# Wider products in a chunked recurrence, key loads between block copies, and a reordered first chunk

### What does this kernel compute?

```python
# stage 1, per token t
y[t] = q[t] @ state
state = state + beta[t] * outer(k_n[t], v[t] - k_n[t] @ state)   # k_n = k / |k|
# stage 2: each row goes to its best expert of 8 (384 -> 1024 -> 384)
out[row] = gate_w * sigmoid_gate * (relu(x @ w1[e]) @ w2[e])
# stage 3: all 4 experts, weighted by given shares
out = sum(p[:, e] * (relu(x @ w1[e]) @ w2[e]) for e in range(4))
```

### What does the change do?

The products of the two inverse levels write 64 columns in place of 32, taking in the operand of the next head too; the next head's product then overwrites the second half, so only the last head's is 32 wide. `predict`, `solve`, `advance` and `read_out` write 64 columns in place of 48, each head with its own stretch of 64 columns in the bank; the last head of each half stays 48 wide. VectorE and ScalarE read 48 columns of each 64. SyncE's loop issues the loads of the keys (`load_kt`, `load_k`) between the copies of Gram blocks, two blocks at a time. In the first chunk the loads of the first keys, the first scalings, the loads of chunks 3 and 4 and VectorE's work are put in another order.

```diff
--- before.py
+++ after.py
@@ -440,9 +440,9 @@
                     first_down(2 * i)
                     first_down(2 * i + 1)
 
-            def blocks_written(n):
+            def blocks_written(n, first, last):
                 sp.wait_ge(r_ok, 2 * n + 2)
-                for u in range(NU // 2 if n < 2 else 0, NU):
+                for u in range(first, last):
                     rows, cols = slice(BS * u, BS * u + BS), slice(BS * (u % 4), BS * (u % 4) + BS)
                     sp.dma_start(gram_blocks[n % 2, u].rearrange("h j i -> j h i"), R[rows, n % NR, :, cols])\
                       .then_inc(gram_out[n % 2], 16)
@@ -468,15 +468,15 @@
             load_kt(0, 0)
             load_kt(0, 1)
             sp.dma_start(beta_sb[:], beta.rearrange("p (c h) -> p c h", h=NPAIR)).then_inc(beta_in, 16)
-            sp.wait_ge(k_in[0], 32)
+            sp.wait_ge(kt_in[0], 32)
             load_kt(1, 0)
             load_kt(1, 1)
             sp.dma_start(const_sb[:], const).then_inc(const_in, 16)
-            blocks_written(0)
+            blocks_written(0, NU // 2, NU)
             blocks_out(0)
             load_kt(2, 0)
             load_kt(2, 1)
-            blocks_written(1)
+            blocks_written(1, NU // 2, NU)
             load_q(1, 0)
             load_q(1, 1)
             blocks_out(1)
@@ -490,15 +490,15 @@
             sp.dma_start(wg[:], gates).then_inc(wg_in, 16)
             load_q(2, 0)
             load_q(2, 1)
-            blocks_in(1)
-            blocks_written(2)
             load_k(3, 0)
             load_k(3, 1)
-            blocks_out(2)
+            blocks_in(1)
             load_kt(4, 0)
             load_kt(4, 1)
+            blocks_written(2, 0, NU)
             load_q(3, 0)
             load_q(3, 1)
+            blocks_out(2)
             load_vt(1, 0)
             load_vt(1, 1)
             load_padding()
@@ -509,12 +509,20 @@
                     load_w1(sp, 1)
                 expert_ahead(c, 0)
                 if c + 3 < NC:
-                    blocks_written(c + 3)
-                    blocks_out(c + 3)
+                    blocks_written(c + 3, 0, 2)
                 if c + 5 < NC:
                     load_kt(c + 5, 0)
+                if c + 3 < NC:
+                    blocks_written(c + 3, 2, 4)
+                if c + 5 < NC:
+                    load_kt(c + 5, 1)
+                if c + 3 < NC:
+                    blocks_written(c + 3, 4, 6)
                 if c + 4 < NC:
                     load_k(c + 4, 0)
+                if c + 3 < NC:
+                    blocks_written(c + 3, 6, NU)
+                    blocks_out(c + 3)
                 sp.wait_ge(read_mm, 2 * c + 1)
                 expert_ahead(c, 1)
                 if c + 1 < NC:
@@ -527,8 +535,6 @@
                 front_rows(c - 2)
                 sp.wait_ge(read_mm, 2 * c + 2)
                 expert_ahead(c, 3)
-                if c + 5 < NC:
-                    load_kt(c + 5, 1)
                 if c + 2 < NC:
                     blocks_in(c + 2)
                 if c + 1 < NC:
@@ -789,6 +795,17 @@
                         last = mul(bank[1][half_rows(a), CH * (h % NH):CH * (h % NH) + CH], kq_h[:, 0], kq_h[:, 1])
                 last.then_inc(p_mm, 1)
 
+            def with_next(h):
+                return slice(h, min(h + 2, NPAIR))
+
+            def two_heads(tile, a, h, x0, x1):
+                return tile[half_rows(a), with_next(h)].rearrange("p h (b x) -> p (h b) x", b=2)[:, :, x0:x1]
+
+            def level_out(a, h):
+                return bank[2][half_rows(a), 32 * h:min(32 * h + 64, 32 * NPAIR)]
+
             def level16_left(n):
                 pe.wait_ge(r_ok, 2 * n + 2)
                 pe.wait_ge(x16_ok, n + 1)
@@ -796,42 +813,45 @@
                     pe.wait_ge(y32_ok, n)
                 for h in range(NPAIR):
                     for a in HALVES:
-                        odd = X16[half_rows(a), h].rearrange("p (b x) -> p b x", b=2)[:, :, 0:BS]
-                        last = mul(bank[2][half_rows(a), 32 * h:32 * h + 32], R[half_rows(a), n % NR, h], odd)
+                        last = mul(level_out(a, h), R[half_rows(a), n % NR, h], two_heads(X16, a, h, 0, BS))
                 last.then_inc(z16_mm, 1)
 
             def level16_right(n):
                 pe.wait_ge(z16_ok, n + 1)
                 for h in range(NPAIR):
                     for a in HALVES:
-                        even = Y[half_rows(a), n % NY, h].rearrange("p (b x) -> p b x", b=2)[:, :, BS:2 * BS]
-                        last = mul(bank[2][half_rows(a), 32 * h:32 * h + 32], Z16[half_rows(a), h], even)
+                        last = mul(level_out(a, h), Z16[half_rows(a), h], two_heads(Y[:, n % NY], a, h, BS, 2 * BS))
                 last.then_inc(y16_mm, 1)
 
             def level32_left(n):
                 pe.wait_ge(x32_ok, n + 1)
                 for h in range(NPAIR):
                     for a in HALVES:
-                        last = mul(bank[2][half_rows(a), 32 * h:32 * h + 32], R[half_rows(a), n % NR, h], X32[half_rows(a), h])
+                        last = mul(level_out(a, h), R[half_rows(a), n % NR, h], X32[half_rows(a), with_next(h)])
                 last.then_inc(z32_mm, 1)
 
             def level32_right(n):
                 pe.wait_ge(z32_ok, n + 1)
                 for h in range(NPAIR):
                     for a in HALVES:
-                        last = mul(bank[2][half_rows(a), 32 * h:32 * h + 32], Z32[half_rows(a), h],
-                                   Y[half_rows(a), n % NY, h, 32:64])
+                        last = mul(level_out(a, h), Z32[half_rows(a), h], Y[half_rows(a), n % NY, with_next(h), 32:64])
                 last.then_inc(y32_mm, 1)
 
-            def small(p, h):
-                return slice(D * (h % NH), D * (h % NH) + D)
+
+            def wide(h):
+                return CH if h % NH < NH - 1 else D
+
+            def small(b, a, h):
+                return bank[b][half_rows(a), CH * (h % NH):CH * (h % NH) + wide(h)]
+
+            def columns(tile, a, h):
+                return tile[half_rows(a)].rearrange("p h d -> p (h d)")[:, D * h:D * h + wide(h)]
 
             def predict(c, p):
                 pe.wait_ge(s_ok, 2 * c + p - 1)
                 for h in heads(p):
                     for a in HALVES:
-                        last = mul(bank[3 + p][half_rows(a), small(p, h)], kq_sb[half_rows(a), c % NKQ, 0, h],
-                                   state[half_rows(a), c % 2, h])
+                        last = mul(small(3 + p, a, h), kq_sb[half_rows(a), c % NKQ, 0, h], columns(state[:, c % 2], a, h))
                 last.then_inc(e_mm, 1)
 
             def solve(c, p):
@@ -843,16 +863,15 @@
                     pe.wait_ge(e_ok, 2 * c + p - 1)
                 for h in heads(p):
                     for a in HALVES:
-                        e = vt_sb[half_rows(a), 0, h] if c == 0 else err[half_rows(a), h]
-                        last = mul(bank[3 + p][half_rows(a), small(p, h)], Y[half_rows(a), c % NY, h], e)
+                        e = columns(vt_sb[:, 0] if c == 0 else err, a, h)
+                        last = mul(small(3 + p, a, h), Y[half_rows(a), c % NY, h], e)
                 last.then_inc(f_mm, 1)
 
             def advance(c, p):
                 pe.wait_ge(delta_ok, 2 * c + p + 1)
                 for h in heads(p):
                     for a in HALVES:
-                        last = mul(bank[3 + p][half_rows(a), small(p, h)], kt_sb[half_rows(a), c % NKT, D * h:D * h + CH],
-                                   delta[half_rows(a), h])
+                        last = mul(small(3 + p, a, h), kt_sb[half_rows(a), c % NKT, D * h:D * h + CH], columns(delta, a, h))
                 last.then_inc(s_mm, 1)
 
             def read_out(c, p):
@@ -863,11 +882,11 @@
                 for h in heads(p):
                     if c >= 1:
                         for a in HALVES:
-                            pe.matmul(bank[5 + p][half_rows(a), small(p, h)], kq_sb[half_rows(a), c % NKQ, 1, h],
-                                      state[half_rows(a), c % 2, h], start=True, stop=False)
+                            pe.matmul(small(5 + p, a, h), kq_sb[half_rows(a), c % NKQ, 1, h],
+                                      columns(state[:, c % 2], a, h), start=True, stop=False)
                     for a in HALVES:
-                        last = pe.matmul(bank[5 + p][half_rows(a), small(p, h)], PT[half_rows(a), c % NPT, h],
-                                         delta[half_rows(a), h], start=(c == 0), stop=True)
+                        last = pe.matmul(small(5 + p, a, h), PT[half_rows(a), c % NPT, h], columns(delta, a, h),
+                                         start=(c == 0), stop=True)
                 last.then_inc(read_mm, 1)
 
             def gates_turned(c):
@@ -1211,7 +1230,8 @@
                 act.wait_ge(read_mm, 2 * c + p + 1)
                 if c >= NST:
                     act.wait_ge(scattered[c % NST], 16 * NP * (c // NST))
```

(27 more changed lines are left out.)

### Where does the old version spend its time?

How to read it: one execution, slowest core, us unless ns; L and a number is a source line. 1 busy time by engine, 2 the same in 40 slices (tenths; PEclk the granted TensorE clock), 3 DMA queues, 4 the chain that set the end, 5 groups by cost and what they waited for, 6 DMA issues and landing times.

```text
span 1454.4 us, 37111 instructions
## 1 busy us (share of the span) xinstructions
PE 1392.4 (96%) x14209; PEld 1274.7 (88%) x14210; DVE 1025.5 (71%) x1924; ACT 346.1 (24%) x811; POOL 382.1 (26%) x462
## 2 busy tenths in 40 slices
PE   5799999999999999998999999999999999999996
PEld 5789898988899999997899999999999999999996
DVE  5567776654666656658877777777777777777774
ACT  2345555442011111113211111111111111111110
POOL 1000101012544444356321212121212122222225
PEclk7999999999999999999999999999999999999998
DMA  6544554343533333010000000000000000000003
GB/s 136 109 99 107 124 107 100 77 138 108 188 115 110 109 109 104 24 34 23 12 11 22 16 16 22 11 22 11 22 11 22 11 22 11 22 11 22 11 18 112
DMA packets 101978, 85.70 MB, mean 59 GB/s; under 512 B 57520, under 2 KB 93488, under 8 KB 101872
## 3 DMA queue, kind: packets, MB, share of 16 engines
q1 hardware_dynamic: 84464, 51.52, 14.3%
q10 hardware_dynamic: 14336, 22.95, 4.8%
q0 software_dynamic: 3072, 9.71, 1.9%
HBM read 67.97 MB, written 16.18 MB: 58 GB/s over the span
## 4 chain that ended last, share of the span: by engine, by line
PE 91%; DVE 4%; ACT 2%; DMA 1%; issue 1%; SPq 0%; another core or an unknown queue 0%; ACTq 0%; POOLq 0%; POOL 0%; DVEq 0%
PE bank L982 23%; PE bank L980 23%; PE bank L981 23%; PE bank L751 14%; PE bank L1016 2%; PE bank L866 2%; PE bank L869 1%; PE bank L886 1%; ACT R L1176 1%; PE bank L987 1%; DMA kq_sb<-in_kq_dram 1%; PE bank L877 1%; DVE sums L1813 1%; DVE x_mixed L1800 0%; DMA kt_sb<-in_kt_dram 0%
## 5 line engine op out<-in xcount | busy, mean ns | idle before, releaser
L1828 DVE SCALAR_TENSOR_TENSOR y_all<-bank,aux_all,y_all 128x384 f32<-128x384 f32 x360 | 217.8, 615 | 107.2 <-PE bank L982 100.5
L1813 DVE TENSOR_TENSOR sums<-bank,sums 128x512 f32<-128x512 f32 x336 | 223.6, 688 | 60.0 <-PE bank L982 47.0
L980 PE MATMUL bank<-v2h,gTh 128*128 128x384 f32 x768 | 257.4, 335 | 1.8 <-DVE y_all L1828 0.7
L982 PE MATMUL bank<-v2h,gTl 128*128 128x384 f32 x768 | 257.2, 335 | 0.0
L1375 ACT ACTIVATE gTh<-sums 128x512 fp32r<-128x512 f32 x192 | 111.0, 625 | 614.3 <-PE bank L982 610.5
L981 PE MATMUL bank<-v2l,gTh 128*128 128x384 f32 x768 | 256.9, 334 | 0.0
L628 POOL TENSOR_TENSOR w_split_sb<-w_raw,w_split_sb 128x384 fp32r<-128x384 f32 (+1 forms) x98 | 110.3, 1171 | 155.4 <-ACT w_split_sb L1329 143.3
L980 PEld LDWEIGHTS bank<-v2h,gTh 128*128 128x128 f32 x768 | 144.2, 188 | 4.6 <-DVE y_all L1828 1.0
L981 PEld LDWEIGHTS bank<-v2l,gTh 128*128 128x128 f32 x768 | 144.2, 188 | 1.8
L982 PEld LDWEIGHTS bank<-v2h,gTl 128*128 128x128 f32 x768 | 144.2, 188 | 0.0
L1817 DVE SCALAR_TENSOR_TENSOR gTl<-sums,gTh 128x512 fp32r<-128x512 f32 x192 | 139.4, 767 | 5.0 <-ACT gTh L1375 1.6
(11 more groups left out here) (239 smaller groups left out, 2789.7 us busy)
## 6 DMA issues: line engine op xcount, KB each, us to landing
w_raw<-in_moe_w_dram ACTq DMA_DIRECT2D x13, 1536.0 KB, 6.3
xs_in<-x_rows SPq DMA_DIRECT2D x31, 203.0 KB, 2.4
v_raw<-in_moe_w_dram SPq DMA_DIRECT2D x15, 384.0 KB, 3.2
kq_sb<-in_kq_dram SPq DMA_DIRECT2D x28, 192.0 KB, 4.0
kt_sb<-in_kt_dram SPq DMA_DIRECT2D x24, 196.0 KB, 3.4
vt_sb<-in_vt_dram SPq DMA_DIRECT2D x24, 192.0 KB, 4.0
vA_raw<-in_moe_w_dram SPq DMA_DIRECT2D x15, 256.0 KB, 2.6
kq_sb<-in_kq_dram SPq DMA_DIRECT2D x14, 256.0 KB, 4.3
```

The lines of the kernel that those rows point to most:

```text
L980: pe.matmul(dst, lh, rh, start=first, stop=False)
L982: return pe.matmul(dst, ll, rh, start=False, stop=last)
L1813: dve.tensor_tensor(out_, x, y, ALU.add).then_inc(sum_ok, 1)
L1828: dve.scalar_tensor_tensor(out=a, in0=src, scalar=share, in1=a, op0=ALU.mult, op1=ALU.add).then_inc(acc_ok, 1)
```

### How fast was the old version?

| what | before |
|---|---|
| time, median of 3 runs | 1444.76 us (1443.43 to 1446.5) |
| profiled execution's own time | 1456.23 us |
| span of the profiled execution | 1454.4 us |
| PE busy | 1392.4 us (96%) |
| PEld busy | 1274.7 us (88%) |
| DVE busy | 1025.5 us (71%) |
| ACT busy | 346.1 us (24%) |
| POOL busy | 382.1 us (26%) |
| share of PE in the chain that ended last | 91% |

### What happened to the run time?

Run time stayed within half a per cent, down by 0.42%.

| what | before | after |
|---|---|---|
| time, median of 9 runs each | 1444.26 us (1441.24 to 1448.8) | 1440.16 us (1435.44 to 1441.04) |
| ratio, 95% interval | | 0.9958 (0.9943 to 0.9974) |
| span of the profiled execution | 1454.4 us | 1438.4 us |
| PE busy / PEld busy | 1392.4 / 1274.7 us | 1383.0 / 1269.0 us |
| DVE / ACT / POOL busy | 1025.5 / 346.1 / 382.1 us | 1029.6 / 345.9 / 376.3 us |

The change makes the kernel 4.1 us faster by the medians, 0.42%. The two spans differ by 16 us, which is mostly chance: the profiled execution of the kernel before took 1456.23 us, above all nine of its timed runs, so sizes are taken from medians and the traces are read for mechanisms only.

The account below looks back on a forecast made before the run. TensorE was taken to set the pace nearly everywhere, with DMA, VectorE and ScalarE mattering where its chain waits. Gains of 10 us at the start, minus 6 for width, plus 1.5 for the clock, gave 1438.5 us, range 1430 to 1445.

Parts of the forecast that it names:

- The step that priced width: Inverse-level and 48-column passes on TensorE: wider products cost 0.55 us a chunk, 6 us over eleven chunks.
- The step that gave 1 or 2 us to fewer dips of the clock: Steady chunks: fewer clock dips, as that of 226 to 230 us at 0.61, might pay 1 or 2 us.
- The step that gave 10 us to the order of the first chunk: Start of the kernel: shorter waits, faster products and ScalarE give 13 us, less 3 for new waits.
- The two waits that it counted on: TensorE at the start: 6.75 us for chunk 3's keys should vanish; of 3.42 us for X32, 2.5 come back.
- ScalarE's new beginning: First Gram half: ScalarE no longer waits for the second keys before scaling it, counted as 1 us gained.
- new waits behind the old ones: Start of the kernel: new waits may take 3 us of the 13 us gained there.
- Its opposite case: Wide products cost 0.15 us per pass, 15 us in all; only 9 us return: 1451 us; slower had 0.08.

### Why was the prediction right, and where its terms were not?

The forecast was 1438.5 us, range 1430 to 1445, faster with chance 0.78; the kernel took 1440.16 us against 1444.26, ratio 0.9958. Sign and size held, but the size by luck. The forecast added up 10 us gained by the first chunk's order, 6 us lost by the wider products and 1.5 us gained by fewer stretches at the low clock. The first term was several times too large, the second wrong in sign, and the errors cancelled.

**The main cause of the gain is the wide products, which were forecast as its price.** Alone they took the kernel from 1445.89 to 1442.03 us (ratio 0.9977, 0.9959 to 0.9995), more than half of the 0.42%, and of the three parts of the change theirs is the only gain clear of zero. The new order of the first chunk alone gave 0.9987 (0.9969 to 1.0006), and the key loads between the copies 1.0002 (0.9979 to 1.0025). The product of the three ratios is 0.9966, which agrees with the 0.9958 (0.9943 to 0.9974) of the whole.

**The step that priced width, 0.55 us a chunk and 6 us in all, was wrong: width costs nothing.** It read 0.98 us for 32 Gram products of 64 columns as the rate of 64 columns, and set it against 1.84 us for 64 products of 32 columns. (By these figures the price would even have been 0.9 us a chunk: four passes at 0.12 us and five at 0.08.) The 0.98 us stayed 0.98 after the change, while 64 products of 64 columns took 1.84 us; so the surplus belongs to the short Gram groups and not to the columns. An undisturbed chunk takes 23.95 us with wide and 23.96 us with narrow products. Start to start is 29 ns at 32 as at 64 columns; only with level products of 128 columns does it grow, to 50 ns, and then the kernel took 1496.3 us. Each product brings a weight load (PEld is busy 22.5 us of such a chunk), and this is the likely reason for the 29 ns, but no run separates it from other fixed costs of a product.

**The step that gave 1 or 2 us to fewer dips of the clock was right in direction, and is the mechanism of the gain, at two to four times the size.** Over 35 runs the kernel before has a mean granted clock of 0.9805, over 12 runs the one with the wide products alone 0.9844. That is 56 against 45 us at 1.2 GHz instead of 2.4. Among the 35 runs themselves the time grows by 0.39 us for each us more at the low clock, so 11 us less are worth an estimated 4.4 us, and 3.9 us by the medians were measured. The first chunk's order alone left the clock where it was, at 0.9802, and the whole change has 0.9872 over its nine runs.

Forced pauses show it in bulk. With a pause of up to 2.5 us in each of seven chunks the kernel took 1481.42 us with narrow products and 1455.18 us with wide ones, at mean clocks of 0.962 and 0.983. Behind a pause of 2.5 us the narrow kernel was granted 1.2 GHz for at least 8 us of gapless work and the wide one was back at 2.4 GHz within 4 us. Widening only the level products, half of whose passes come right behind the pause, gave 1453.16 us, as good as all, and in its trace the clock never fell behind a forced pause. The Trainium skill ("TensorE: Matmul & The Clock Gate", "What's actually happening") says the clock follows how busy TensorE has been; here both kernels were busy 4.00 us of 4.00 by the profile and were granted 0.50 and 1.00, so the busy share of a profile doesn't tell the two apart. Why width makes this difference stays open.

In the unforced kernels the pauses are few and come by chance, and single traces scatter. The six steady chunks from chunk 2 to 8 take 2.3 us less on average in six traces with wide products than in four with narrow ones, but nearly all of that comes from one trace, the slow one of the kernel before; and of the four narrow ones three have a chunk of 26 to 28 us there, of the six wide ones none is above 25.6. Further back, from the `advance` of chunk 10 to the first product of the expert stage, the difference is 3.0 us (48.0 against 51.0 us on average, 46.2 to 50.2 against 47.4 to 52.4). A good part of the gain seems to come there, in the last chunk of the recurrence, which the prediction didn't consider.

**The step that gave 10 us to the order of the first chunk was mis-sized: it is worth about 2 us.** Alone it took 1444.44 against 1445.89 us. The two waits that it counted on did shrink (6.75 us for chunk 3's keys to nothing, 3.42 for the operand X of a level pass to 0.96), but three things took the time back.
- ScalarE's new beginning, forecast as 1 us gained, seems to lose 2 us. It does scale the first Gram half 2.1 us earlier, but the second chunk's scaling comes 2.7 us later; SyncE waits for the second chunk's blocks before it copies out the first inverse, this copy takes 4.0 instead of 2.7 us, and TensorE's chain starts at 32.72 instead of 30.26 us. With ScalarE's old beginning the first-chunk order took 1442.23 against 1444.44 us, and the whole change 0.9938 of before against 0.9958 and 0.9952; the intervals overlap in both pairs.
- Chunk 3's keys ahead of the second inverse fill the DMA engines: SyncE waits 5.0 instead of 2.0 us for the copy out, and TensorE pauses 3.3 instead of 0.4 us. Moved behind, the kernel took 1437.11 instead of 1439.19 us, a difference that is not clear of noise.
- Chunk 1 takes 28.63 us instead of 23.96. It waits 0.82 and 2.43 us for chunk 4's keys and queries, and the low clock follows. TensorE reaches this chunk 5.5 us sooner, but SyncE issues the queries only 0.5 us sooner, behind its eight copies of chunk 2's inverse. Removing these waits brought nothing: a pause of 2.52 us, without a wait that the profile shows, took their place.

The prediction allowed 3 us for new waits behind the old ones: the right thought, at about a quarter of the size. Its opposite case, 1451 us by a width that costs where the clock is low, didn't happen: at the low clock, too, passes of 64 products took no longer wide (3.34 to 3.63 us) than narrow (3.57 to 3.63 us).

### What carries over to other kernels?

Where small products are bound by something that each of them brings along, widen them up to the width at which start to start grows (here above 64 columns), first of all the ones around a recurrent pause: it cost nothing and shortened the slow stretch behind the pause. Price width only from groups of the same length that differ in nothing else. When a load is moved ahead, look at which small copy of the critical chain it now stands in front of, and read the gain a chunk or two later and not at the wait that it removed: here 5.5 us of lead shrank to 0.8 us in one chunk, since the next chunk's loads had not moved with TensorE. Where traces scatter, compare the granted clock over all runs: it showed here what single traces could not.

### What did the runs show of the hardware?

- A pause as short as 1.1 us on TensorE was followed by 9 us of products at half pace when these were 32 and 48 columns wide (158.18 to 167.07 us in the narrow paused kernel: passes of 64 in 3.57 and 3.63 us), though TensorE was busy throughout. With the level products 64 wide, a pause of 1.12 us at the same place was followed by passes of 64 in 2.06 and 2.01 us.
- 64x64 fp32 products in pairs on the two halves start 29 ns apart with 32 and with 64 columns and 50 ns apart with 128; at the low clock 53 ns with 32 columns.
- TensorE paused 3.31 us for nothing that the profile shows while 256 KB loads of keys were in the queues, and 0.41 us when they were issued later; a third kernel, with the loads later too, paused 2.42 us. In ten traces TensorE went on from this pause 2.4 to 2.8 us behind a 16 KB packet on an instruction queue, early or late as this was.
